# Turning gathered expert rows on VectorE in 32x32 squares instead of on TensorE, in a routed two-layer kernel

## The chip, the cores and the metric

The kernel runs on one core of a Trainium2 chip. The metric is the device time of one execution in microseconds. Three runs of the kernel before gave 418.58, 418.68 and 419.06 us; the median, 418.68 us, is what the change is measured against. All data are float32. Large products are made of three matmuls each: an operand is split into a part `hi` that the fast float32 matmul format holds exactly and a remainder `lo`, and hi x lo, lo x hi and hi x hi are summed.

## The reference

Three stages follow one another. Only the last one is touched.

```python
attn = decayed linear attention over (2, 8, 768, 64)      # -> x, 1536 tokens of 512
h = relu(x @ w_in); g = sigmoid(conv3(h)); x2 = (h * g) @ w_out
logits = x2 @ w_gate                                       # 8 experts
e = argmax(logits) or the expert of the token before, by a local gate
out[t] = softmax(logits[t])[e] * (relu(x2[t] @ w1[e]) @ w2[e])   # 512 -> 1024 -> 512
```

Every token goes to exactly one of eight experts, so the expert stage handles 1536 rows, sorted by expert and cut into blocks of 128 rows. With these inputs there are 17 blocks.

## The kernel before, in words

TensorE computes attention, then the first mixture (`win`, `wout`), whose result x2 is copied by ScalarE from PSUM to `x2n` and stored by the SP queue to a DRAM tensor `x2_rows`, 128 tokens at a time. Routing tables are made meanwhile: `gidx` holds for each block (a column) and each of its 128 slots (a partition) the number of the token in that slot.

The expert stage runs over blocks g = 0 to 16, one `step` each. An expert that owns several blocks runs `first_step` for its first and `step` for the rest; all engines have a loop of their own over the same blocks and meet at semaphores. A block goes like this:

- POOL (GpSimd) gathers the 128 rows of 512 numbers of a block into `xg` with one indirect DMA (`gather`, L447 to L454), two blocks ahead in its own order: it first waits until `xg` is free (`xg_free`).
- TensorE, `step` L1297, in this order: 12 matmuls of `w1_part(0, k)`, 6 of `w1_part(1, 0..1)`, `turn_h(g, 0)`, 6 of `w1_part(1, 2..3)`, `turn_x(g+1)`, then `second_layer`: 3 matmuls of `w2_part(0)`, `turn_h(g, 1)`, 21 matmuls of `w2_part(1..7)`. A turn is four transposes of 128x128 through TensorE into PSUM. `turn_h` turns the hidden rows `hs` (L1262), `turn_x` the gathered input of the next block (L1236).
- ScalarE, `step` L652: `evac_before` (scaled output of the block before, `os`), `relu(g, 0)` L632, `h_hi(g, 0)` L643 (hi part of the turned hidden rows), `relu(g, 1)`, `x_hi(g+1)` L638, `h_hi(g, 1)`.
- VectorE, `step` L932: `h_lo(g, 0)` L929, `x_lo(g+1)` L921, `h_lo(g, 1)`: the remainders.
- `second_layer` waits before `w2_part(0)` for `h_lo(g, 0)` (`hT_done` 2g+1) and before `w2_part(4)` for `h_lo(g, 1)` (`hT_done` 2g+2). `turn_h(g, a)` waits for `relu(g, a)`.
- POOL scatters the finished rows `os` to the output (L463).

Between blocks ScalarE makes the hi parts of the next experts' weights (`weights_hi`, L584) and VectorE the lo parts (`weights_lo`, L916), 1024 columns at a time, eight pieces per expert. In `first_step` one such piece, number 3 of the next expert's w1, stands between the turns: on ScalarE before `h_hi(g, 0)`, on VectorE after `h_lo(g, 0)` and before `x_lo`. The others follow after the block: for an expert with two blocks, two pieces after the first and five after the last; for an expert with a single block all seven at once. The SP queue loads raw weights in 1 MB transfers (L353), released by VectorE's pieces.

Before the loops, block 0's rows are partly gathered from an early copy and partly selected by one-hot products out of `x2n` (`first_rows`, `last_rows`), and block 1 is gathered and turned by TensorE (`turn_x(1)`).

Of the kernel before, what the change touches and what calls it, by code (L numbers as in the profile page):

```python
# [28 lines left out]
P = 128  # L29
# [18 lines left out]
WPE = 8  # L48
KEEP_ABOVE = -1.5 * 2.0 ** -23
# [14 lines left out]
C_END = C_ONE + 1  # L64
# [7 lines left out]
def constants():  # L72
# [27 lines left out]
    c[:, C_ONE] = 1.0  # L100
    first = np.zeros((P, C_FIRST))
# [7 lines left out]
def build(nc, qkv, w_in, conv_w, w_out, w_out_t, w_gl, w_exp, decay_c, const_c, first_c, out):  # L109
# [37 lines left out]
    hs = at("hs", [P, FF], F32, 140)  # L147
    os_ = at("os", [P, DM], F32, 194)
# [36 lines left out]
    idr = top("idr", [BE, BE], F32R)  # L185
    warm = top("warm", [P, 512], BF16)
    gidx = top("gidx", [P, NTAB], F32)
# [4 lines left out]
    gnow = top("gnow", [P, 1], U32)  # L192
# [3 lines left out]
    ident = con[:, C_ID:C_ID + P]  # L196
    out_rows = out.rearrange("b s d -> (b s) d")

    ctx = ExitStack()
    with ctx:  # L200
# [75 lines left out]
        gathered, rows_known = sem("gathered"), sem("rows_known")  # L276
        xg_free = sem("xg_free")
# [21 lines left out]
        psP1, psHT, psXT, psO = bank(0, 2), bank(2, 2), bank(4), bank(5)  # L299

# [22 lines left out]
        def _(sp):  # L323
# [47 lines left out]
            for n in range(2):  # L371
                h = slice(DM // 2 * n, DM // 2 * n + DM // 2)
                sp.wait_ge(x2_out, TT + n)
                sp.dma_start(x2_rows[T - P:T, h], x2n[:, (TT - 1) % 3, h]).then_inc(x2_stored[(TT - 1) % 3], 16)
                if n == 0:
                    sp.wait_ge(gathered, 16)
                    raw(1, 1, raw_w2, raw_w2_in, (0,))
# [28 lines left out]
        def _(pool):  # L406
# [79 lines left out]
            nc.gpsimd.tensor_copy(gnow[:], gidx[:, 0:1]).then_inc(g_copied, 1)  # L486
# [10 lines left out]
            nc.gpsimd.tensor_copy(gnow[:], gidx[:, 1:2]).then_inc(g_copied, 1)  # L497
            pool.wait_ge(g_copied, 2)
            pool.sem_inc(rows_known, 1)
            for j in range(3):  # L500
                pool.wait_ge(x2_stored[j], 32 * (TT // 3) - 16 * (j == 1))
# [4 lines left out]
            pool.wait_ge(gathered, 32)  # L506
            gather(2)
# [21 lines left out]
            pool.wait_ge(gathered, 16 * end + 32)  # L529
# [4 lines left out]
        def _(act):  # L534
# [52 lines left out]
            for b in range(B):  # L587
# [30 lines left out]
                for j in range(TB):  # L618
# [6 lines left out]
                    nc.scalar.copy(x2n[:, j % 3, :], psX[b][j]).then_inc(x2_out, 1)  # L625
# [9 lines left out]
            def x_hi(g):  # L635

                act.wait_ge(xg_free, g + 2)
                nc.scalar.copy(xT[:, 0].rearrange("p k t -> p (k t)"), psXT).then_inc(xT_hi, 1)  # L638
# [13 lines left out]
            def step(g):  # L652
# [5 lines left out]
                x_hi(g + 1)  # L658
                h_hi(g, 1)

            def first_step(g, e, slot):
# [7 lines left out]
                x_hi(g + 1)  # L669
                h_hi(g, 1)  # L670

            for n in range(2):
                act.wait_ge(x2_done, TT + n)
                h = slice(DM // 2 * n, DM // 2 * n + DM // 2)
                nc.scalar.copy(x2n[:, (TT - 1) % 3, h], psXh[n]).then_inc(x2_out, 1)
# [7 lines left out]
            x_hi(1)  # L683
# [30 lines left out]
        def _(dve):  # L714
# [204 lines left out]
            def x_lo(g):  # L919
                dve.wait_ge(xT_hi, g + 1)  # L920
                nc.vector.tensor_tensor(xT[:, 1].rearrange("p k t -> p (k t)"), psXT,  # L921
# [10 lines left out]
            def step(g):  # L932

                h_lo(g, 0)
                x_lo(g + 1)
                h_lo(g, 1)

            def first_step(g, e, slot):

                h_lo(g, 0)  # L940
                if e is not None:
                    weights_lo(0, e, slot, (3,))
                x_lo(g + 1)
                h_lo(g, 1)
# [3 lines left out]
            for n in range(2):  # L948
                if n == 1:
# [4 lines left out]
                                        ALU.subtract).then_inc(x0_lo if n == 0 else xT_done, 1)  # L954
            h_lo(0, 0)
# [435 lines left out]
```

## Time and profile before

| what | value |
|---|---|
| median of 3 runs | 418.68 us |
| the profiled execution's own time | 419.02 us |
| its span in the trace | 416.9 us |
| TensorE matmul busy | 405.5 us, 97% |
| TensorE weight load busy | 342.1 us, 82% |
| VectorE busy | 228.8 us, 55% |
| ScalarE busy | 209.7 us, 50% |
| POOL busy | 105.1 us, 25% |
| DMA queue of SP | 58.87 MB, 35.9% of 16 engines |
| DMA queue of POOL | 8.13 MB, 5.7% |

The span runs from the first to the last instruction; 2.1 us of the execution lie outside it. Busy time of TensorE is modelled from starts and overlaps from one matmul to the next, so the distance between starts is what a matmul costs, not its duration. The granted TensorE clock is 0.997 over the span.

### The profile page before, as it was taken

The page shows a single profiled execution, that of the slowest core. Times are in us where ns is not written, and L with a number is a line of the kernel's source. Part 1 is how long each engine was busy: PE and PEld are TensorE (multiplying, and loading weights), DVE is VectorE, ACT ScalarE, POOL GpSimd, SP SyncE. Part 2 cuts the span into 40 slices and gives each one's busy share as a digit, 9 for nine tenths or more (in the row PEclk, how much of TensorE's full clock was granted, in tenths as well). Part 3 has the DMA queues.
Part 4 walks back from the last instruction along what each step waited for, and adds up shares of the span by engine and source line. Part 5 has one row for each costly group of instructions (what it writes and reads, how often), then busy time and mean ns, then how long its engine had stood idle before and what let it go on. Part 6 is the DMA issues. An engine that isn't in the chain of part 4 may idle for free.

```text
span 416.9 us, 7057 instructions
## 1 busy us (share of the span) xinstructions
PE 405.5 (97%) x2597; PEld 342.1 (82%) x2598; DVE 228.8 (55%) x293; ACT 209.7 (50%) x293; POOL 105.1 (25%) x104
## 2 busy tenths in 40 slices
PE   7999999999999999999999999999999999999992
PEld 3888799887889987879788888888888888888881
DVE  4788739973004879477376511106961273655640
ACT  2334678670214865380557423327852563747640
POOL 3344873000000000026622212213232222322320
PEclk9999999999999999999999999999999999999998
DMA  8999900000520007753474711015691173572500
GB/s 291 406 412 415 396 6 2 0 2 0 201 91 12 2 0 314 292 192 109 169 290 150 328 50 50 26 50 201 269 416 54 44 307 155 181 291 64 222 17 25
DMA packets 16152, 67.74 MB, mean 162 GB/s; under 512 B 2623, under 2 KB 4159, under 8 KB 11776
## 3 DMA queue, kind: packets, MB, share of 16 engines
q1 hardware_dynamic: 12928, 58.87, 35.9%
q0 software_dynamic: 2912, 8.13, 5.7%
q10 hardware_dynamic: 288, 0.41, 0.3%
q8 instruction: 16, 0.26, 0.2%
q14 instruction: 8, 0.07, 0.0%
HBM read 58.49 MB, written 10.22 MB: 165 GB/s over the span
## 4 chain that ended last, share of the span: by engine, by line
PE 92%; DMA 5%; SPq 1%; ACT 1%; issue 0%; POOL 0%; DVE 0%; POOLq 0%; ACTq 0%
PE ps L996 26%; PE ps L998 25%; PE ps L997 25%; DMA kv<-qkv 5%; PE ps L1262 4%; PE ps L1236 2%; PE ps L1047 2%; PE ps L1044 2%; PE ps L1026 1%; PE ps L1093 1%; PE ps L1010 1%; PE ps L1072 0%; PE ps L1168 0%; PE ps L1102 0%; PE ps L1159 0%
## 5 line engine op out<-in xcount | busy, mean ns | idle before, releaser
L929 DVE TENSOR_TENSOR hT<-ps,hT 128x512 fp32r<-128x512 f32 x34 | 23.5, 691 | 88.5 <-ACT hT L643 88.5
L916 DVE TENSOR_TENSOR wx<-raw_w,wx 128x1024 fp32r<-128x1024 f32 x56 | 65.1, 1218 | 2.8 <-ACT wx L584 1.6
L996 PE MATMUL ps<-wx,hT 128*128 128x512 f32 x136 | 56.1, 413 | 0.3 <-issue 0.3
L584 ACT CAST wx<-raw_w 128x1024 fp32r<-128x1024 f32 x56 | 55.0, 1049 | 0.0
L996 PE MATMUL ps<-wx,xT 128*128 128x512 f32 x136 | 54.7, 402 | 0.2 <-DVE xT L952 0.2
L998 PE MATMUL ps<-wx,xT 128*128 128x512 f32 x136 | 53.2, 391 | 0.0
L998 PE MATMUL ps<-wx,hT 128*128 128x512 f32 x136 | 53.1, 391 | 0.0
L997 PE MATMUL ps<-wx,xT 128*128 128x512 f32 x136 | 53.0, 390 | 0.0
L997 PE MATMUL ps<-wx,hT 128*128 128x512 f32 x136 | 53.0, 390 | 0.0
L996 PE MATMUL ps<-x,win 128*128 128x384 f32 x128 | 43.2, 337 | 0.0
L998 PE MATMUL ps<-x,win 128*128 128x384 f32 x128 | 42.8, 334 | 0.0
L997 PE MATMUL ps<-x,win 128*128 128x384 f32 x128 | 42.8, 334 | 0.0
L632 ACT ACTIVATE hs<-ps 128x512 f32<-128x512 f32 x34 | 20.3, 597 | 39.9 <-PE ps L998 39.8
L996 PE MATMUL ps<-wout,hg 128*128 128x512 f32 (+1 forms) x104 | 39.9, 384 | 0.0
L784 DVE SCALAR_TENSOR_TENSOR cv<-hpad,cvw,cv 128x768 f32<-128x768 f32 x16 | 18.5, 1154 | 39.0 <-ACT cv L600 39.0
L997 PE MATMUL ps<-wout,hg 128*128 128x512 f32 (+1 forms) x104 | 38.9, 374 | 0.0
L998 PE MATMUL ps<-wout,hg 128*128 128x512 f32 (+1 forms) x104 | 38.9, 374 | 0.0
L463 POOL DMA_INDIRECT out<-os,snow x16 | 18.9, 1182 | 70.2 <-ACT os L650 70.2
L643 ACT CAST hT<-ps 128x512 fp32r<-128x512 f32 x34 | 19.9, 586 | 23.2 <-PE ps L1262 23.2
L477 POOL TENSOR_TENSOR bk<-ge 128x240 f32<-128x240 f32 x1 | 0.6, 587 | 118.3 <-DVE ge L877 118.3
L998 PEld LDWEIGHTS ps<-wx,hT 128*128 128x128 f32 x136 | 25.5, 188 | 5.6
L998 PEld LDWEIGHTS ps<-wx,xT 128*128 128x128 f32 x136 | 25.5, 188 | 5.5
(162 smaller groups left out, 760.0 us busy)
## 6 DMA issues: line engine op xcount, KB each, us to landing
raw_w<-w_exp SPq DMA_DIRECT2D x28, 1024.0 KB, 4.7
qk<-qkv SPq DMA_DIRECT2D x7, 768.0 KB, 9.7
raw_first<-w_exp SPq DMA_DIRECT2D x4, 1024.0 KB, 8.0
kv<-qkv SPq DMA_DIRECT2D x4, 768.0 KB, 11.5
x_rows<-x2n SPq DMA_DIRECT2D x11, 256.0 KB, 2.8
kv<-qkv SPq DMA_DIRECT2D x7, 384.0 KB, 10.2
x_early<-x2n SPq DMA_DIRECT2D x10, 256.0 KB, 2.3
win_raw<-w_in SPq DMA_DIRECT2D x4, 512.0 KB, 12.2
```

The lines of the kernel that those rows point to most:

```text
L463: nc.gpsimd.indirect_dma_start(out_rows, bass.IndirectOffsetOnAxis(snow[:, 0:1], 0), os_[:], None, bounds_check=T - 1, oob_is_err=False).t ...
L584: nc.scalar.copy(wx[:, slot, 0, c], raw).then_inc(wx_hi[w], 1)
L632: nc.scalar.activation(hs[:, 512 * a:512 * a + 512], psP1[:, 512 * a:512 * a + 512], ACT.Relu).then_inc(h_done, 1)
L643: nc.scalar.copy(hT[:, 0, 4 * a:4 * a + 4, :].rearrange("p k t -> p (k t)"), psHT[:, 512 * a:512 * a + 512]).then_inc(hT_hi, 1)
L784: nc.vector.scalar_tensor_tensor(c[:], hp[:, 0:S], cvw[:, f, 0:1], c[:], ALU.mult, ALU.add).then_inc(tap0, 1)
L916: nc.vector.tensor_tensor(wx[:, slot, 1, c], raw, wx[:, slot, 0, c].bitcast(F32), ALU.subtract).then_inc(w2_lo_dve if w else w1_lo_dve, 1)
L929: nc.vector.tensor_tensor(lo, psHT[:, 512 * a:512 * a + 512], hi.bitcast(F32), ALU.subtract).then_inc(hT_done, 1)
L996: mm(o, lh, rl, start=first, stop=False)
L997: mm(o, ll, rh, start=False, stop=False)
L998: return mm(o, lh, rh, start=False, stop=last)
L1044: mm(y[D * h:D * h + D, ys], state[i % 2][:, h, :, c - 1], qs[j][:, cs], start=True, stop=False, skip_group_check=True)
L1262: last = nc.tensor.transpose(psHT[:, P * k:P * k + P], hs[:, P * k:P * k + P], ident)
```

## The change

Blocks 2 and later are gathered in four quarters. The gathered row of 512 numbers is cut into four pieces of 128. Quarter q of the free axis of `xg`, at partition 32a+j, receives piece a of the row in slot 32q+j. With this layout a transpose of independent 32x32 squares on VectorE, one instruction with a read step of four numbers, gives the fully turned input `xF` in SBUF. It needs four indirect DMAs per block, with indices `gidx4` of 128x4 per block that are made once: a mask multiplication on VectorE, four small matmuls (`spread`) and one `tensor_scalar`. The features that one 128-partition tile holds are now 4p+k and not 128k+p, so w1 is laid out accordingly on the host, w_out's columns are reordered in pairs, the copies of x2 to `x2n` write pairs at a distance, and the remaining TensorE turns of block 0 and 1 read `xg` and `x2n` with a step of four. The last 128 rows of x2 are stored in one transfer instead of two.

In the steps, TensorE's `turn_x` goes away for blocks 2 and later. VectorE's order becomes `h_lo(g, 0)`, `turn_x(g+1)`, `h_lo(g, 1)`, `x_lo(g+1)`, and in `first_step` the weight piece after them. ScalarE's becomes `relu(g, 1)`, `h_hi(g, 1)`, `x_hi(g+1)`. `x_hi` and `x_lo` read `xF` in SBUF instead of PSUM. TensorE's `turn_h(g, 1)` moves two matmuls later, to before the third matmul of `w2_part(1)`.

```diff
             def gather(g):
                 pool.wait_ge(xg_free, g + 1)
-                nc.gpsimd.tensor_copy(gnow[:], gidx[:, bass.ds(g, 1)]).then_inc(g_copied, 1)
+                nc.gpsimd.tensor_copy(gnow[:], gidx4[:, bass.ds(g, 1), :].rearrange("p n q -> p (n q)")
+                                      ).then_inc(g_copied, 1)
                 pool.wait_ge(g_copied, g + 1)
                 pool.sem_inc(rows_known, 1)
-                nc.gpsimd.indirect_dma_start(
-                    xg[:], None, x2_rows, bass.IndirectOffsetOnAxis(gnow[:, 0:1], 0)).then_inc(gathered, 16)
+                for q in range(NQ):
+                    nc.gpsimd.indirect_dma_start(
+                        xg[:, P * q:P * q + P], None, x2_quarters,
+                        bass.IndirectOffsetOnAxis(gnow[:, q:q + 1], 0)).then_inc(quartered, 16)
...
@@ POOL
             def step(g):
                 scatter_before(g)
-                pool.wait_ge(gathered, 16 * g + 32)
+                pool.wait_ge(quartered, 64 * g)
                 gather(g + 2)
...
             pool.wait_ge(gathered, 32)
+            pool.wait_ge(g_quarters, 1)
             gather(2)
...
@@ ScalarE, the end of step
                 relu(g, 1)
-                x_hi(g + 1)
                 h_hi(g, 1)
+                x_hi(g + 1, xF[:].rearrange("p k t -> p (k t)"))
...
@@ VectorE
+            def turn_x(g, waited):
+                dve.wait_ge(quartered, waited)
+                nc.vector.transpose(xF[:].rearrange("p k (q t) -> p k q t", q=NQ),
+                                    xg[:].rearrange("p (q i k) -> p k q i", q=NQ, k=KD)).then_inc(xg_free, 1)
...
             def first_step(g, e, slot):
                 h_lo(g, 0)
+                turn_x(g + 1, 64 * g)
+                h_lo(g, 1)
+                x_lo(g + 1, xF[:].rearrange("p k t -> p (k t)"))
                 if e is not None:
                     weights_lo(0, e, slot, (3,))
-                x_lo(g + 1)
-                h_lo(g, 1)
...
+            nc.vector.tensor_tensor(gmask[:], gidx[:].unsqueeze(1).to_broadcast([P, NQ, NTAB]),
+                                    con[:, C_QUAD:C_QUAD + NQ].unsqueeze(2).to_broadcast([P, NQ, NTAB]),
+                                    ALU.mult).then_inc(g_masked, 1)
             h_lo(0, 0)
-            x_lo(1)
+            x_lo(1, psXT)
             h_lo(0, 1)
+            dve.wait_ge(g_spread, 1)
+            nc.vector.tensor_scalar(gidx4[:].rearrange("p n q -> p q n"), psSpread.rearrange("p (q n) -> p q n", q=NQ),
+                                    float(NQ), con[:, C_QUARTER:C_QUARTER + 1], ALU.mult,
+                                    ALU.add).then_inc(g_quarters, 1)
...
@@ TensorE
                 w2_part(0, slot)
-                turn_h(g, 1)
-                for k in range(1, KF):
+                w2_part(1, slot, lambda: turn_h(g, 1))
+                for k in range(2, KF):
...
                 w1_part(1, 3, slot)
-                turn_x(g + 1)
                 second_layer(g, e, slot)
...
-                    last = nc.tensor.transpose(psX0[:, k, :], xg[:, P * k:P * k + P], ident)
+                    last = nc.tensor.transpose(psX0[:, k, :], xg[:, k:DM:KD], ident)
...
+            def spread():
+                pe.wait_ge(g_masked, 1)
+                for a in range(NQ):
+                    last = mm(psSpread[TR * a:TR * a + TR, :], con[:, C_FOLD:C_FOLD + TR],
+                              gmask[:].rearrange("p q n -> p (q n)"), start=True, stop=True)
+                last.then_inc(g_spread, 1)
```

## Rows read from the trace of the kernel before

**Rows 1.** The page, part 4: the chain that ended last, by line.
```profile
PE ps L996 26%; PE ps L998 25%; PE ps L997 25%; DMA kv<-qkv 5%; PE ps L1262 4%; PE ps L1236 2%; PE ps L1047 2%; PE ps L1044 2%; PE ps L1026 1%; PE ps L1093 1%; PE ps L1010 1%; PE ps L1072 0%; PE ps L1168 0%; PE ps L1102 0%; PE ps L1159 0%
```

**Rows 2.** Window of one block: length, busy per engine (instructions), clock, DMA share, GB/s.
```profile
241.63:253.90 12.27, 12.27 (x63) 10.19 (x61) 2.08 (x3) 3.54 (x6) 2.40 (x4) 1.00 0.13 43
```

**Rows 3.** Timeline of one block, TensorE: start us, us.
```profile
278.27 0.60 PE L1262 MATMUL ps<-con,hs 128*128 128x128 f32 x4
...
280.10 0.60 PE L1236 MATMUL ps<-con,xg 128*128 128x128 f32 x4
280.46 0.48 PE L996 MATMUL ps<-wx,hT 128*128 128x512 f32 x1
280.77 0.39 PE L997 MATMUL ps<-wx,hT 128*128 128x512 f32 x1
...
281.23 0.60 PE L1262 MATMUL ps<-con,hs 128*128 128x128 f32 x4
...
283.96 0.39 PE L997 MATMUL ps<-wx,hT 128*128 128x512 f32 x1
```

**Rows 4.** Timeline of the same block, ScalarE and VectorE: [idle before <-releaser].
```profile
278.91 0.59 ACT L643 CAST hT<-ps 128x512 fp32r<-128x512 f32 x1 [1.20 <-PE ps L1262]
...
279.53 0.69 DVE L929 TENSOR_TENSOR hT<-ps,hT 128x512 fp32r<-128x512 f32 x1 [8.62 <-ACT hT L643]
...
280.30 0.60 ACT L632 ACTIVATE hs<-ps 128x512 f32<-128x512 f32 x1 [0.80 <-PE ps L998]
...
280.80 0.58 ACT L638 CAST xT<-ps 128x512 fp32r<-128x512 f32 x1
...
281.87 0.59 ACT L643 CAST hT<-ps 128x512 fp32r<-128x512 f32 x1 [0.49 <-PE ps L1262]
...
282.49 0.69 DVE L929 TENSOR_TENSOR hT<-ps,hT 128x512 fp32r<-128x512 f32 x1 [0.39 <-ACT hT L643]
```

**Rows 5.** Timeline of block 0, where TensorE waits for VectorE's `h_lo`.
```profile
206.06 0.69 DVE L929 TENSOR_TENSOR hT<-ps,hT 128x512 fp32r<-128x512 f32 x1 [3.90 <-ACT hT L643]
...
206.85 0.47 PE L996 MATMUL ps<-wx,hT 128*128 128x512 f32 x1 [0.31 <-issue]
207.16 0.39 PE L997 MATMUL ps<-wx,hT 128*128 128x512 f32 x1
```

**Rows 6.** Timeline around the expert with a single block, ScalarE, VectorE and TensorE.
```profile
294.16 0.58 ACT L643 CAST hT<-ps 128x512 fp32r<-128x512 f32 x1 [0.52 <-PE ps L1262]
...
295.72 8.04 DVE L916 TENSOR_TENSOR wx<-raw_w,wx 128x1024 fp32r<-128x1024 f32 x7 [0.26 <-issue]
...
301.96 0.59 ACT L632 ACTIVATE hs<-ps 128x512 f32<-128x512 f32 x1
...
302.83 0.60 PE L1262 MATMUL ps<-con,hs 128*128 128x128 f32 x4
...
304.09 0.69 DVE L929 TENSOR_TENSOR hT<-ps,hT 128x512 fp32r<-128x512 f32 x1 [0.33 <-ACT hT L643]
```

**Rows 7.** Timeline after five weight pieces in a row (the other experts), ScalarE, VectorE.
```profile
289.38 0.60 ACT L632 ACTIVATE hs<-ps 128x512 f32<-128x512 f32 x1 [1.59 <-PE ps L998]
...
291.79 0.69 DVE L929 TENSOR_TENSOR hT<-ps,hT 128x512 fp32r<-128x512 f32 x1 [2.59 <-ACT hT L643]
```

**Rows 8.** One line's instructions, POOL's gather: ns min/median/max.
```profile
L453 POOL DMA_INDIRECT xg<-x_rows,gnow x17: 976/995/1003, 208.5 to 404.7; - x17
```

**Rows 9.** Timeline of POOL: gather, and scatter with the wait for its landing.
```profile
227.37 1.37 POOL L463 DMA_INDIRECT out<-os,snow  x1 [5.13 <-ACT os L650]
...
233.12 0.99 POOL L453 DMA_INDIRECT xg<-x_rows,gnow  x1 [0.81 <-POOL gnow L450]
235.10 0.54 POOL L459 CAST snow<-sidx 128x1 uint32 x1 [0.99 <-DMA out<-os,snow]
```

**Rows 10.** The page, part 6: transfers of x2 rows, KB each, us to landing.
```profile
x_rows<-x2n SPq DMA_DIRECT2D x11, 256.0 KB, 2.8
```

**Rows 11.** Weight loads, grouped by line and form: busy us, mean ns.
```profile
L1044 PEld LDWEIGHTS ps<-qs,state 128*64 128x64 f32 x160 | 12.6, 194 | 0.3
L1047 PEld LDWEIGHTS ps<-probs,kv 128*64 128x64 f32 x192 | 12.1, 139 | 1.3 <-issue 0.5
```

More of the change, by code:

```diff
@@ L48 @@
 WPE = 8
+TR = 32
+NQ = P // TR
 KEEP_ABOVE = -1.5 * 2.0 ** -23
@@ L63 @@
 C_ONE = C_OFF + BE
-C_END = C_ONE + 1
+C_FOLD = C_ONE + 1
+C_QUAD = C_FOLD + TR
+C_QUARTER = C_QUAD + NQ
+C_END = C_QUARTER + 1
 C_GC = H
@@ L370, in _ @@
                 sp.dma_start(x2_rows[t * P:(t + 1) * P, :], x2n[:, t % 3, :]).then_inc(x2_stored[t % 3], 16)
[L371 to L377, printed above, removed]
+            sp.wait_ge(gathered, 16)
+            raw(1, 1, raw_w2, raw_w2_in, (0,))
+            sp.wait_ge(x2_out, TT + 1)
+            sp.dma_start(x2_rows[T - P:T, :], x2n[:, (TT - 1) % 3, :]).then_inc(x2_stored[(TT - 1) % 3], 16)
             sp.wait_ge(x2_done, TT + 1)
@@ L528, in _ @@
                 bounds_check=T - 1, oob_is_err=False).then_inc(scattered, 16)
-            pool.wait_ge(gathered, 16 * end + 32)
+            pool.wait_ge(quartered, 64 * end)
             pool.wait_ge(scattered, 16 * end + 16)
@@ L682, in _ @@
             relu(0, 1)
-            x_hi(1)
+            x_hi(1, psXT)
             h_hi(0, 1)
@@ L934, in step @@
                 h_lo(g, 0)
-                x_lo(g + 1)
+                turn_x(g + 1, 64 * g)
                 h_lo(g, 1)
+                x_lo(g + 1, xF[:].rearrange("p k t -> p (k t)"))
             def first_step(g, e, slot):
                 h_lo(g, 0)
+                turn_x(g + 1, 64 * g)
+                h_lo(g, 1)
+                x_lo(g + 1, xF[:].rearrange("p k t -> p (k t)"))
                 if e is not None:
                     weights_lo(0, e, slot, (3,))
-                x_lo(g + 1)
-                h_lo(g, 1)
             dve.wait_ge(tables, 1)
@@ L992, in _, with three @@
             warm_up(7, bank(7))
-            def three(o, lh, ll, rh, rl, first, last):
+            def three(o, lh, ll, rh, rl, first, last, amid=None):
                 mm(o, lh, rl, start=first, stop=False)
                 mm(o, ll, rh, start=False, stop=False)
+                if amid:
+                    amid()
                 return mm(o, lh, rh, start=False, stop=last)
@@ L1272, in w1_part, with w2_part @@
                     last.then_inc(p1_done, 1)
-            def w2_part(k, slot):
+            def w2_part(k, slot, amid=None):
                 c = slice(FF * KD + DM * k, FF * KD + DM * k + DM)
                 last = three(psO, hT[:, 0, k, :], hT[:, 1, k, :], wx[:, slot, 0, c], wx[:, slot, 1, c],
-                             k == 0, k == KF - 1)
+                             k == 0, k == KF - 1, amid)
                 if k == KF - 1:
@@ L1324, in _ @@
             turn_x(1)
+            spread()
             pe.wait_ge(o_done, 1)
@@ L1368, in tiles, with halves @@
         return w.reshape(-1, P, w.shape[-1]).transpose(1, 0, 2).reshape(P, -1)
+    def halves(w):
+        return w.reshape(-1, P, 2, KD // 2).transpose(0, 2, 1, 3).reshape(w.shape)
     decay_c, const_c, first_c = constants()
@@ L1374 @@
         "conv_w": inputs["moe_conv_w"].reshape(3, KF, P).transpose(2, 1, 0),
-        "w_out": tiles(inputs["moe_w_out"]),
+        "w_out": tiles(halves(inputs["moe_w_out"])),
         "w_out_t": tiles(inputs["moe_w_out"].T).reshape(P, KD, FF),
```

42 lines of the change are left out of this document (27 added, 15 removed).

## The prediction

> **What bounds the kernel now.** I read the chain of work that ended last first: nearly all of it is TensorE, three quarters the three matmul lines of the products, L1262 (`turn_h`) 4% and L1236 (`turn_x`) 2% [rows 1]. TensorE never stops in a block: the window of one block is 12.27 us and TensorE is busy for 12.27 of them, at the full granted clock of 1.00, 2.4 GHz [rows 2]. So a TensorE instruction that goes away is worth its slot, if what stands behind it is ready. Whether it is ready decides this case, so next I read one block as a timeline and put every time relative to `turn_h(g, 0)` at 278.27 [rows 3, 4]:
>
> - `turn_h(g, 0)` 0.00; `h_hi(g, 0)` starts +0.64; `h_lo(g, 0)` +1.26 to +1.95.
> - `turn_x` +1.83; first product of `w2_part(0)` +2.19; second +2.50.
> - `relu(g, 1)` +2.03 to +2.63; `turn_h(g, 1)` +2.96; `h_hi(g, 1)` +3.60; `h_lo(g, 1)` +4.22 to +4.91.
> - the second product of `w2_part(4)` +5.69.
>
> The reader is to see that `w2_part(0)` needs `h_lo(g, 0)`, done at +1.95, and that the transposes at +1.83 stand exactly in front of it. They are work, but they also cover a wait.
>
> **The turn that goes away.** Its slot is 0.44 us: from 280.10 to the second product at 280.77 is 0.67, where two products without turns lie 0.23 apart. Sixteen blocks (g = 1 to 16) would give 7.0 us. But without it TensorE wants to start `w2_part(0)` at +1.83, before `h_lo` ends at +1.95. What a restart costs is shown in block 0, where TensorE does wait there: VectorE ends at 206.75, the second product starts at 207.16, 0.41 later [rows 5]. Then the second product comes at 1.95 + 0.41 = +2.36, against +2.50 before: 0.14 us saved, not 0.44. The chain turn_h, `h_hi`, `h_lo` has the same length as before, and nothing in the change shortens it.
>
> **The turn moved two products later.** From the second product: third +2.59, two of part 1 at +2.82 and +3.04, `turn_h(g, 1)` at +3.27. `relu(g, 1)` is done at +2.63, so that costs nothing; at the old place it would have stood at +2.82, also after the relu. Copied offsets give `h_lo(g, 1)` +4.53 to +5.22. TensorE now has 7 products, not 9, to cover it: 0.36 from the turn to the first product, 0.31 to the next (both as from 280.10 to 280.46 to 280.77), then 0.23 each puts the second product of `w2_part(4)` at +5.54 without a wait; the restart gives 5.22 + 0.41 = +5.63. Before it was +5.69, so a block gains 0.06 us; with a restart of 0.39 twice 0.10. Sixteen blocks: 1.0 to 1.6, I take **-1.3 us**.
>
> **ScalarE and VectorE at the experts' borders.** `x_hi` now comes after `h_hi(g, 1)`, 0.5 us apart [rows 4], so everything queued behind (weight pieces, `evac_before`, the next relu) is 0.5 later relative to `turn_h(g, 1)`. After five pieces ScalarE had 1.59 and VectorE 2.59 us of idle time [rows 7]: covered. After seven pieces, which happens once, it is not. Put T at `turn_h(g, 1)` = 294.16 - 0.64 = 293.52 [rows 6]. TensorE wants the next `turn_h(g, 0)` at T + 9.31 before, and at T + 8.94 after (0.37 less: 2.73 against 2.36 to the second product of part 4). The relu ended at T + 9.03; now T + 9.53: a stall of 0.6. Worse on VectorE: `h_lo(g, 1)` T + 1.26, `x_lo` +1.87, the moved weight piece +2.48, then the seven from +3.63, 8.04 long, to T + 11.67. The next `h_lo(g, 0)` ends at about T + 12.3, TensorE's second product follows at 12.7, against 8.94 + 2.36 = 11.3 without the backlog. Before, that `h_lo` had 0.33 idle in front. **+1.4 us**, once. Half of it is the piece moved from before `x_lo` to behind it.
>
> **VectorE's turn.** Not shown in the trace. It lies between `h_lo(g, 0)` (pitch 0.61, so from +1.87) and `h_lo(g, 1)` at +4.53, so anything under 2.6 us costs 0. The nearest row is 0.69 for as many elements; the upper bound I take is 2.4, two weight pieces of 1024, still free. `x_hi` and `x_lo` end some 2 us before the next block and cost 0. This cover is gone if the gather is late.
>
> **The gathers.** Four per block. POOL is released at about +2.6; a cast and the 0.81 gap [rows 9] put the first at +3.5. A gather takes 0.995 us [rows 8], 1.37 is the row of an indirect DMA issued while VectorE works off weight pieces [rows 9], so the last is issued at +7.5 to +9.0. From there to landing: 2.8 us for plain x2 stores [rows 10]; 6.4 us for the scatter that ended at 228.74 and was waited for until 235.10 beside weight loads [rows 9]. So +10.3 to +15.4. VectorE may start the turn as late as 12.2 + 4.53 - 0.69 = +16.0 without anyone noticing: 0 in the sum, but only 0.6 us of margin at the bad end. Behind VectorE's wait stand `h_lo(g, 1)`, for which TensorE waits at `w2_part(4)`, `x_lo` and the weight pieces; behind ScalarE's `x_hi` its pieces and the evacuation. POOL's own queue holds the scatter, whose tile is needed a block later. The port rule: the POOL instruction is longer, 1.37 against 0.995, beside VectorE's two-input pieces. The Trainium skill (SBUF — State Buffer, Who interferes with whom) says that a VectorE instruction with two SBUF inputs and a GpSimd instruction that reads SBUF exclude each other for its whole length; by that rule each of the four may wait a full piece, which would leave no margin.
>
> **The front.** `spread` is four small matmuls; by the transposes' slots 0.1 each, 0.4. It falls into the 0.31 us that TensorE waits for `h_lo(0, 0)` [rows 5]: +0.1. gather(2) now also waits for the index table, after `h_lo(0, 1)`, about 2 us later than before; the block has the slack, 0 to 1.0, I take 0. The last x2 rows go in one store, 256 KB instead of two halves, behind the second half in either case: 0, at most 0.4. Stationary operands read with a step of four: the trace has such a load, `state` with a step of five, 194 ns against 139 for a dense one [rows 11]; 24 loads x 0.055 = 1.3 at most, and loads overlap matmuls, so 0. The Trainium skill (Advanced Engine Details and Errata, Memory Cachelines) says that accesses each falling in another 16-byte line are penalised; the longer load agrees with it. ScalarE's strided copies lie before TensorE needs them.
>
> **The sum.** 419.02 (the profiled execution: 416.9 span and 2.1 around it) - 1.3 + 1.4 + 0.1 = 419.2. That execution is 0.34 above the median of 418.68; on the median the forecast is **418.9 us**.
>
> **Rivals.**
> - *The whole slot is won*: `h_lo(g, 0)` is ready in some way that I don't see, every block saves 0.44: 418.7 - 7.0 + 1.4 = 413. For it: TensorE is 97% busy. Against it: block 0. Chance 0.10.
> - *Part of it is won*: restarts are cheap (0.2 less at each of the two waits, some 0.2 per block) or the single-block border costs little: 415.5 to 417.8, say 417. Chance 0.14.
> - *The quarters land late* (the other side): the last quarter lands more than 7 us after its issue beside the weight loads. It decides from +16.0 on. If it is 0.4 late in seven blocks at the experts' borders, 418.9 + 2.8 = 421.7. For it: 6.4 us in rows 9, four transfers with shorter rows. Against: loads run in only part of the blocks. Chance 0.22.
> - *VectorE's turn is slow*: above 2.6 us it is paid in each block. At 3.1 us, 0.5 x 16 = 8: 427. For it only the longer strided load of rows 11, and beside it the cache line rule named above. Chance 0.06.
> - *My forecast*: the waits eat the slot. 0.48, with a range of its own from 417.8 to 419.9.
>
> **How the numbers follow.** A measurement of this kernel can tell about 0.2%, 0.84 us, from no change. Faster (below 417.8): 0.10 + 0.13 + 0.02 = 0.25. Slower (above 419.5): 0.21 + 0.06 + 0.06 of my own case = 0.33. Same: 0.42. The range leaves out the full win, the slow turn and the far end of the late quarters, together 0.2: 416.3 to 422.0.
>
> **What would show it.** In the profile after: no L1236 beyond block 1; TensorE idle before the first product of `w2_part(0)` some 0.2 to 0.3 us in each block, released by VectorE's `hT`, and a little before `w2_part(4)`; a block's length 12.2, not 11.8; one wait of over 1 us after the seven pieces. I am wrong if the block measures 11.8 or if VectorE's turn waits for a DMA.

## The result, and the profile after

The kernel after takes 429.5 us (median of 4 runs, 428.67 to 430.33) against 418.71 for the kernel before beside it: ratio 1.0256, interval 1.0233 to 1.028. The forecast was 418.9 with a range up to 422.0, so it was wrong by 10.6 us. The profiled spans are 427.4 and 416.9, 10.5 apart, with granted clocks of 0.992 and 0.997, and 1.00 in every block window shown. It falls only in the last stretch, to 0.82 after and 0.92 before, where TensorE has run out of work; the clock is not the matter.

I cut both spans at two landmarks, the first `turn_h(g, 0)` and the one sixteen blocks later. Lines of the kernel after: L1029, L1030, L1033 the products, L1297 `turn_h`, L1203 the one-hot products of `last_rows`, L940 VectorE's turn, L953 `h_lo`, L945 `x_lo`, L934 VectorE's weight pieces, L463 and L468 POOL's cast and gather, L479 the scatter.

| stretch | before | after | difference |
|---|---|---|---|
| up to the first `turn_h(g, 0)` | 204.75 | 206.29 | +1.54 |
| sixteen blocks | 196.32 | 200.92 | +4.60 |
| from there to the end | 15.83 | 20.19 | +4.36 |

The sixteen blocks after took 12.20, 12.25, **13.73**, 12.20, 12.22, 12.23, 12.24, **12.95**, **14.52**, 12.24, 12.23, 12.42, 12.26, 12.62, 12.22, 12.39; before, all lay between 12.18 and 12.30. Windows of a plain block after, and of the two around the seven pieces (columns as in [rows 2], with the number of instructions behind each busy time):

```profile
268.89:281.12 12.23, 12.18 (x57) 9.63 (x56) 2.98 (x4) 3.58 (x6) 5.52 (x7) 1.00 0.13 43
293.36:306.31 12.95, 12.35 (x58) 9.46 (x56) 10.05 (x11) 10.42 (x15) 7.29 (x6) 1.00 0.70 279
306.31:320.83 14.52, 12.50 (x56) 9.70 (x57) 8.49 (x9) 6.36 (x9) 7.37 (x9) 1.00 0.77 308
```

"The seven pieces" are the seven weight pieces in a row at the expert with a single block. A plain block gained almost nothing (12.27 to 12.23 [rows 2]), while in the third line TensorE stands still for 2 us. Part 4 of the page, the chain that ended last, by engine:

```profile
PE 26%; DMA 7%; issue 4%; POOL 3%; DVE 2%; POOLq 1%; ACT 0%; DVEq 0%
```

This chain reaches back only to 229.18 us, so its shares can't be held against those of [rows 1]; but what was nearly all TensorE now has DMA and POOL in it: the gather. VectorE's turn by group (busy, mean ns | idle before it, releaser), and POOL's gathers as one line's instructions (ns min/median/max), which answers to [rows 8]:

```profile
L940 DVE STREAM_TRANSPOSE xF<-xg 128x512 f32<-128x512 f32 x16 | 17.5, 1091 | 14.1 <-DMA xg<-x_rows,gnow 14.0
```
```profile
L468 POOL DMA_INDIRECT xg<-x_rows,gnow x68: 940/1076/1973, 213.3 to 415.4; - x68
```

The turn itself takes 1.09 us, well inside the 2.6 that were free. But VectorE waits 14.0 us in sum for its input. One such gather as a timeline, POOL and then VectorE:

```profile
297.72 0.19 POOL L463 CAST gnow<-gidx 128x4 uint32 x1 [3.93 <-DVE xF L940]
298.72 1.49 POOL L468 DMA_INDIRECT xg<-x_rows,gnow  x1 [0.81 <-POOL gnow L463]
300.52 1.92 POOL L468 DMA_INDIRECT xg<-x_rows,gnow  x1 [0.30 <-issue]
302.74 1.97 POOL L468 DMA_INDIRECT xg<-x_rows,gnow  x1 [0.30 <-issue]
305.01 1.96 POOL L468 DMA_INDIRECT xg<-x_rows,gnow  x1 [0.30 <-issue]
```
```profile
298.67 0.68 DVE L945 TENSOR_TENSOR xT<-xF,xT 128x512 fp32r<-128x512 f32 x1
299.27 9.17 DVE L934 TENSOR_TENSOR wx<-raw_w,wx 128x1024 fp32r<-128x1024 f32 x8
308.35 0.68 DVE L953 TENSOR_TENSOR hT<-ps,hT 128x512 fp32r<-128x512 f32 x1
312.13 1.09 DVE L940 STREAM_TRANSPOSE xF<-xg 128x512 f32<-128x512 f32 x1 [3.10 <-DMA xg<-x_rows,gnow]
```

The turn that freed `xg` began at 296.43. The cast and its gap end at 298.72, four quarters beside VectorE's pieces last until 306.97, the last one lands at 312.13: 15.7 us from turn to turn, in blocks of 12.2. That turn was itself 1.13 late, and it passed this on to the gather behind it.

Not every execution pays that much here. In the runs with dense operands and with the early index table, told below, VectorE's wait at this gather is 1.03 and 1.10 us instead of 3.10 and the block is 13.22 and 13.18 long instead of 14.52. The first two quarters with the early table:

```profile
298.09 0.99 POOL L468 DMA_INDIRECT xg<-x_rows,gnow  x1 [0.81 <-POOL gnow L463]
299.39 1.38 POOL L468 DMA_INDIRECT xg<-x_rows,gnow  x1 [0.30 <-issue]
```

There the first quarter starts 0.04 before VectorE's `x_lo`, at 298.13; with dense operands it starts 0.01 behind it and is as short; in the kernel after it starts 0.05 behind it, and both quarters take about 0.5 longer. Nothing was run to vary this alone, so the reason is only likely; but about 1.3 of the block's 14.52 us hang on such a coincidence.

Why TensorE gained nothing in a plain block shows in its timeline; the last `w1` product, then `w2_part(0)`, `turn_h(g, 1)` two products later:

```profile
282.72 0.40 PE L1033 MATMUL ps<-wx,xT 128*128 128x512 f32 x1
283.17 0.47 PE L1029 MATMUL ps<-wx,hT 128*128 128x512 f32 x1
283.48 0.39 PE L1030 MATMUL ps<-wx,hT 128*128 128x512 f32 x1
...
284.40 0.60 PE L1297 MATMUL ps<-con,hs 128*128 128x128 f32 x4
```

Relative to `turn_h(g, 0)` at 281.12 the second product is at +2.36 and `turn_h(g, 1)` at +3.28.

The end: POOL's closing drain, as one line's instructions (ns, start), of the kernel before and of the one after:

```profile
L200 POOLq DRAIN  x1: 3092/3092/3092, 413.6 to 413.6; - x1
```
```profile
L213 POOLq DRAIN  x1: 7257/7257/7257, 419.9 to 419.9; - x1
```

It is an instruction of POOL's sequencer behind the last wait of the program, which belongs to no line that the diff touches. It grew by 4.17 of the +4.36 us. The DMAs that POOL issues, counted by tile, before and after:

```profile
xg<-x_rows,gnow POOLq DMA_INDIRECT x18
xg<-x_rows,gnow POOLq DMA_INDIRECT x69, 3.3
```

With 17 scatters, the gather from `x_early` and one small load of `snow` in both kernels these are 37 and 88.

### The profile page after: what moved, and what is told of

It reads as the page before. It is cut to its first block and busy times, and to the rows that moved or that the text cites. A ratio compares the mean times of both kernels' runs of the same rounds, so it can differ in the third digit from the quotient of the medians.

```text
span 427.4 us, 7014 instructions
## 1 busy us (share of the span) xinstructions
PE 408.1 (95%) x2541; PEld 336.0 (79%) x2542; DVE 243.8 (57%) x311; ACT 211.3 (49%) x293; POOL 165.0 (39%) x155
## 5 line engine op out<-in xcount | busy, mean ns | idle before, releaser
L468 POOL DMA_INDIRECT xg<-x_rows,gnow x68 | 86.3, 1269 | 29.3 <-POOL gnow L463 13.7
L953 DVE TENSOR_TENSOR hT<-ps,hT 128x512 fp32r<-128x512 f32 x34 | 23.3, 686 | 78.5 <-ACT hT L661 78.3
L934 DVE TENSOR_TENSOR wx<-raw_w,wx 128x1024 fp32r<-128x1024 f32 x56 | 64.6, 1219 | 1.0 <-ACT wx L601 0.7
L1029 PE MATMUL ps<-wx,hT 128*128 128x512 f32 x136 | 55.9, 411 | 4.7 <-DVE hT L953 4.1
L1029 PE MATMUL ps<-wx,xT 128*128 128x512 f32 x136 | 54.7, 402 | 0.2 <-DVE xT L978 0.2
L1033 PE MATMUL ps<-wx,hT 128*128 128x512 f32 x136 | 54.7, 402 | 0.0
L1030 PE MATMUL ps<-wx,hT 128*128 128x512 f32 x136 | 53.4, 392 | 0.0
L1033 PE MATMUL ps<-wx,xT 128*128 128x512 f32 x136 | 53.2, 391 | 0.0
L1030 PE MATMUL ps<-wx,xT 128*128 128x512 f32 x136 | 53.0, 390 | 0.0
L1029 PE MATMUL ps<-x,win 128*128 128x384 f32 x128 | 43.2, 337 | 0.0
L1033 PE MATMUL ps<-x,win 128*128 128x384 f32 x128 | 42.8, 334 | 0.0
L1030 PE MATMUL ps<-x,win 128*128 128x384 f32 x128 | 42.8, 334 | 0.0
L1029 PEld LDWEIGHTS ps<-wx,hT 128*128 128x128 f32 x136 | 25.5, 188 | 19.2 <-issue 9.2
L1029 PE MATMUL ps<-wout,hg 128*128 128x512 f32 (+1 forms) x104 | 40.0, 384 | 0.0
L1030 PE MATMUL ps<-wout,hg 128*128 128x512 f32 (+1 forms) x104 | 38.9, 374 | 0.0
L1033 PE MATMUL ps<-wout,hg 128*128 128x512 f32 (+1 forms) x104 | 38.8, 374 | 0.0
L1033 PEld LDWEIGHTS ps<-wx,xT 128*128 128x128 f32 x136 | 25.5, 188 | 5.5
```

What stands on the lines that cost most here:

```text
L468: nc.gpsimd.indirect_dma_start(xg[:, P * q:P * q + P], None, x2_quarters, bass.IndirectOffsetOnAxis(gnow[:, q:q + 1], 0)).then_inc(quarter ...
L934: nc.vector.tensor_tensor(wx[:, slot, 1, c], raw, wx[:, slot, 0, c].bitcast(F32), ALU.subtract).then_inc(w2_lo_dve if w else w1_lo_dve, 1)
L953: nc.vector.tensor_tensor(lo, psHT[:, 512 * a:512 * a + 512], hi.bitcast(F32), ALU.subtract).then_inc(hT_done, 1)
L1029: mm(o, lh, rl, start=first, stop=False)
L1030: mm(o, ll, rh, start=False, stop=False)
L1033: return mm(o, lh, rh, start=False, stop=last)
```

## The experiments

Three theories for the three stretches. **Drain**: it grows with the number of DMAs that POOL issued, 37 before and 88 after: 4165 ns for 51 more, 82 each. (The recorded expectations say 38, one more than the views list; the differences are the same.) **Gathers**: the quarters come too late, in issue and in landing, and a late one delays the next. **Front**: TensorE's stationary operands read with a step of four load slower. Rivals stand in the expectations. The kernel before was run beside each group of experiments; its median was 418.93, 418.88, 418.81 and 419.55 in the four groups, and each ratio is against its own. Where no interval parts two kernels, I go by block lengths in the profiles.

**One gather of whole rows.** The four quarter gathers from block 2 on become one, everything else stays:
```diff
-                for q in range(NQ):
-                    nc.gpsimd.indirect_dma_start(
-                        xg[:, P * q:P * q + P], None, x2_quarters, ... gnow[:, q:q + 1] ...)
+                nc.gpsimd.indirect_dma_start(
+                    xg[:], None, x2_rows, bass.IndirectOffsetOnAxis(gnow[:, 0:1], 0))
```


> The changed kernel, but each block's input is fetched by one gather of whole rows (128 x 2 KB) as before; VectorE's turn, the orders on all engines and the index tables stay. VectorE then turns rows that do not lie in quarters, so this leaves the arrangement of the input out and the output is not the reference's. Theory 1 (the loop of turn, four issues on POOL, landing, next turn is longer than a block at the experts' borders): no wait of VectorE for the gather, all blocks 12.2 to 12.4 us except the one after the seven weight pieces (13.5), 4.0 to 5 us less than the changed kernel from it. Theory 2 (POOL's closing drain costs 0.0815 us per DMA that POOL issued): 38 DMAs, drain 3.1 us instead of 7.3, 4.2 less. Together 429.5 - 4.5 - 4.2 = 420.8. Rival to 1 (the landing beside the weight loads is slow whatever the number of gathers, so the turn still waits): border waits stay, 425. Rival to 2 (the drain grows with the bytes or rows that were moved): drain stays near 7.3.

Measured 422.04 us, ratio 1.0069 [1.0052, 1.0085], 1.2 above the expectation, since the waiting was worth less than the 4 to 5 expected. VectorE's turn waits for nothing and the drain is that of before:
```profile
L937 DVE STREAM_TRANSPOSE xF<-xg 128x512 f32<-128x512 f32 x16 | 17.3, 1081 | 0.0
```
```profile
L213 POOLq DRAIN  x1: 3092/3092/3092, 416.7 to 416.7; - x1
```
The sixteen blocks take 197.85: 3.07 less than after. So 4.2 of drain and 3.1 of waiting belong to the quarters. The 3.1 sit in three blocks: 1.33 in the third, 1.36 in the ninth (the coincidence above), 0.22 in the fourteenth. What is left against before is the front and 1.53 in the blocks: 16 x 0.05 = 0.8 gained, 1.67 lost in the two around the seven pieces (12.95 and 13.16), 0.66 lost mostly in four more of 12.38 to 12.40. These four are the first blocks of other experts; in the third, as in the same blocks of the kernel after, the second product of `w2_part(0)` stands at +2.52 instead of +2.36. Why was not tested.

**Idle DMAs in the kernel before.** 51 DMAs of 4 bytes on POOL, between attention and routing, where POOL has nothing to do:
```diff
+            for n in range(51):
+                pool.dma_start(idle[0:1, :], const_c[0:1, C_ID:C_ID + 1].bitcast(U32)).then_inc(idled, 16)
+                pool.wait_ge(idled, 16 * n + 16)
```


> The kernel before, with 51 more DMAs of 4 bytes issued by POOL, one after the other, in the time between attention and routing when POOL has nothing to do. Theory 2 (drain 0.0815 us per DMA on POOL's queue): the closing drain goes from 3.09 to 7.25 us and the time from 418.7 to 422.9, all blocks as before. Rival (it grows with gathers, rows or bytes, or with what is still in flight at the end): drain 3.1, time 418.7.

Measured 423.07, ratio 1.0094 [1.0078, 1.0111]. The blocks are unchanged, the drain is not:
```profile
L439 POOL DMA_DIRECT2D idle<-const_c x51: 518/518/571, 65.2 to 177.6; - x51
L201 POOLq DRAIN  x1: 7262/7262/7262, 413.0 to 413.0; - x1
```
Same number of DMAs (88), same drain, with transfers of 4 bytes that ended over 200 us earlier: it grows with the DMAs, not with bytes and not with work under way.

**Dense stationary operands.** TensorE's reads of `x2n` and `xg` are contiguous again:
```diff
...
-x2n[:, t % 3, k:DM:KD]
+x2n[:, t % 3, P * k:P * k + P]
...
-xg[:, k:DM:KD]
+xg[:, P * k:P * k + P]
```


> The changed kernel, with TensorE's stationary operands in the turns and one-hot products of blocks 0 and 1 read densely again (columns 128k to 128k+127 instead of every fourth). This reads other columns, so blocks 0 and 1 are wrong in the output. Theory 3 (the step of four in the stationary operand costs): weight loads of the one-hot products fall from 324 to 191 ns, the first transposition of block 0's hidden rows comes 1.8 us earlier, time 429.5 - 1.8 = 427.7. Rival (the late start comes from ScalarE's strided copies or from the single store): loads shorter but the start moves by under 0.5 us.

Measured 428.32, ratio 1.0227 [1.0206, 1.0249]; the median is 1.2 below that of the kernel after where 1.8 was expected, and the two intervals overlap. The start is the clearer sign: the first `turn_h(g, 0)` comes at 204.28 instead of 206.29. In the profiles of all kernels here whose one-hot products read dense operands it lies between 204.08 and 204.75, in those with the step of four between 205.94 and 207.09. Weight loads by group, after and then with dense reads (busy, mean ns):
```profile
L1203 PEld LDWEIGHTS ps<-oh,x2n 128*128 128x128 f32 x16 | 4.0, 324 | 0.0
```
```profile
L1203 PEld LDWEIGHTS ps<-oh,x2n 128*128 128x128 f32 x16 | 2.1, 191 | 0.1
```
The step of four costs 133 ns a load in `last_rows`: 16 x 0.133 = 2.1 us, about what the start moved, so it is not hidden; the product that belongs to each load has only 128 columns.

**Two gather buffers**, even and odd blocks, so that POOL may start a gather without waiting for the turn of the block before:
```diff
+    xg_even = at("xg_even", [P, DM], F32, 196)
...
-                pool.wait_ge(xg_free, g + 1)
+                pool.wait_ge(xg_free, g)
```


> The changed kernel with a second gather buffer, even blocks in one and odd blocks in the other, chosen by a branch on POOL and on VectorE; a gather waits for the turn of two blocks before and no longer for the last turn. It still waits for the landing of the gather before it. Theory 1 (loop through the turn): a gather starts right after the scatter, some 4 us earlier in the block; VectorE's waits for the gather go (14 us in 7 waits to under 2), blocks at the borders 12.2 to 12.4 but for the one after the seven pieces, time 429.5 - 4.5 = 425.0, drain still 7.3. Rival (POOL alone is too slow at the borders: issue and landing by themselves exceed a block): waits stay in the blocks with weight loads, time 427 to 429.

Measured 428.33, ratio 1.0244 [1.0203, 1.0286], not to be told from the kernel after, and inside the range of the rival that POOL alone is too slow. By group (busy, mean ns | idle):
```profile
L955 DVE STREAM_TRANSPOSE xF<-xg_even 128x512 f32<-128x512 f32 x8 | 8.7, 1089 | 1.6 <-DMA xg_even<-x_rows,gnow 1.6
L955 DVE STREAM_TRANSPOSE xF<-xg 128x512 f32<-128x512 f32 x8 | 8.7, 1085 | 4.1 <-DMA xg<-x_rows,gnow 3.8 <-issue 0.2
```
The waits fall from 14.0 to 5.4 us; the ones at the later borders are gone, and the ninth block is 13.15 instead of 14.52. But the third block grew from 13.73 to 14.42, and the sixteen took 199.80, only 1.1 less. So the loop through one buffer makes the later waits, and something else the early one, on which the expectation of 425.0 failed.

**Issue or landing.** Two kernels share the loop's length out. In the first, the weight loads in the experts' loop are cut to 16 columns of each 2048; in the second VectorE's pieces from the third expert on are cut to 16 columns of 1024:
```diff
+                    sp.dma_start(area[:, 2048 * a:2048 * a + 16], ...)
```
```diff
+                    m = 1024 if isinstance(e, int) and e < 2 else 16
```


> The kernel after with the weight loads inside the experts' loop cut to 16 columns of each 2048 (so the output is not the reference's); VectorE's and ScalarE's pieces stay. Theory (the last quarter lands 4.7 to 5.9 us after its issue because the weight loads fill the queues): every landing takes 1.6 to 1.8 us, POOL's gathers stay at 1.9 to 2.0 beside VectorE's pieces, the loop is 15.5 - 3.3 = 12.2, VectorE's wait for the gather falls from 14 us to under 1.5, total 426.0 to 426.8. Rival (the issue on POOL alone is the cause): the waits stay above 8 us and the total above 428.

Measured 426.93, ratio 1.0195 [1.0178, 1.0212]; waits 1.3 us, and the sixteen blocks take 197.86, as with one gather of whole rows (197.85): with the loads out of the way the quarters cost the blocks nothing. POOL's last quarter of one gather, and the turn that used it:
```profile
229.38 1.97 POOL L475 DMA_INDIRECT xg<-x_rows,gnow  x1 [0.30 <-ACT os L675]
```
```profile
232.90 1.09 DVE L947 STREAM_TRANSPOSE xF<-xg 128x512 f32<-128x512 f32 x1
```


> The kernel after with VectorE's weight pieces from the third expert on cut from 1024 to 16 columns (so the output is not the reference's); the weight loads stay. Theory (POOL's gathers take 1.9 to 2.0 us only where a VectorE piece runs beside them): all quarters take 0.94 to 1.25 us, the landing stays near 4.9 us where loads run, the loop is 1.1 + 1.0 + 5.0 + 4.9 = 12.0, so VectorE's wait for the gather is under 1.5 us behind the third block, and no block shows the backlog after seven pieces: total 423.8 to 424.8. Rival (the long quarters come from the loads or from the gathers themselves): quarters of 1.9 us remain, the waits stay above 8 us.

Measured 426.29, ratio 1.0184 [1.0158, 1.0211]; waits 4.9 us in sum over five turns, none above 1.5. The same gather:
```profile
227.75 0.94 POOL L468 DMA_INDIRECT xg<-x_rows,gnow  x1 [0.30 <-issue]
```
```profile
233.82 1.10 DVE L941 STREAM_TRANSPOSE xF<-xg 128x512 f32<-128x512 f32 x1 [1.43 <-DMA xg<-x_rows,gnow]
```
Without loads the quarter is still 1.97 long but lands between its end at 231.35 and 232.90, within 1.55 us; without pieces it is 0.94 long but lands 5.13 after its end. Issue is stretched by VectorE's pieces, landing by the weight loads, and each alone is nearly enough for the loop to fit. The time here missed its expectation by 1.5 us: I had struck out the long blocks at the border too, and a block of 13.04 stayed, which is ScalarE's: the turn after it waits 0.40 us for the relu.

**The turns of h moved.** `turn_h(g, 0)` one product earlier, `turn_h(g, 1)` one later, first in the kernel after, then with one gather of whole rows:
```diff
-                w1_part(1, 1, slot)
-                turn_h(g, 0)
+                w1_part(1, 1, slot, lambda: turn_h(g, 0), 2)
-                w2_part(1, slot, lambda: turn_h(g, 1))
+                w2_part(1, slot, lambda: turn_h(g, 1), 1)
```
The last argument is how many products of the part stand before the turn. The calls alone are shown; the `-` lines are those of the kernel after.

> The kernel after with turn_h(g, 0) one product earlier (inside w1_part(1, 1), before its third product) and turn_h(g, 1) one product later. Theory (the freed slot is lost to the wait for h_lo(g, 0), which only an earlier turn_h can give back): plain blocks fall from 12.22 to 11.9 to 12.0 us, VectorE's wait for the gather grows because the loop of 15.5 us does not shorten, so the total is 427 to 428.5. Rival (TensorE's products themselves fill 12.2 us, the wait seen before the first product is only hidden time): plain blocks stay at 12.2 and the total at 429.5.

Measured 427.19, ratio 1.0202 [1.0185, 1.0219]: plain blocks 11.93, VectorE's wait for the gather 16.5 us.

> The kernel of e1_one_gather (one gather of whole rows, the quarters left out, so the output is not the reference's) with the turns moved as in e4_turns. Theory: plain blocks 11.95 us against 12.22, no wait for the gather, two blocks at the border after seven pieces still long together by 1.6; total 422.0 - 12 x 0.27 = 418.8. Rival (the slot cannot be had): 422.0.

Measured 417.04, ratio 0.9957 [0.9943, 0.9971], 1.8 below the expectation, which had counted the gain in twelve blocks only: all sixteen are shorter, 193.10 against 197.85 in sum. Window of a plain block of this kernel:
```profile
265.70:277.60 11.90, 11.90 (x58) 9.71 (x57) 2.98 (x4) 3.58 (x6) 2.73 (x4) 1.00 0.13 44
```
TensorE is busy for the whole block again, and the block is 0.37 shorter than before. The freed slot is real; in the change as made most of it is a wait for `h_lo(g, 0)`.

**The old order at the border.** With one gather of whole rows, the fourth `w1` piece back before `h_lo(g, 1)` and `x_hi` back before `h_hi(g, 1)`:
```diff
                 turn_x(g + 1, 16 * g)
+                if e is not None:
+                    weights_lo(0, e, slot, (3,))
                 h_lo(g, 1)
```


> The kernel of e1_one_gather (whole rows in one gather, output not the reference's) with the fourth w1 piece back before h_lo(g, 1) on VectorE and x_hi back before h_hi(g, 1) on ScalarE. Theory (the moved piece and the moved x_hi make the two long blocks at the single-block expert, 12.95 and 13.16): these two fall by 1.1 to 1.5 together, the others stay, total 420.6 to 420.9. Rival (VectorE's turn itself of 1.1 us takes the room there): they fall by less than 0.5 and the total is 421.6 or more.

Measured 420.82, ratio 1.0056 [1.0036, 1.0076]: the two blocks are 12.44 and 12.50. Each half alone:

> The kernel of e1_one_gather with only the fourth w1 piece put back before h_lo(g, 1) on VectorE. Theory (VectorE's backlog makes the block of 13.16, ScalarE's the one of 12.95): 13.16 falls to 12.5, 12.95 stays, total 421.4. Rival (either alone gives back all of the 1.2 us of e7_old_order): 420.8.

Measured 421.78, ratio 1.0064 [1.0047, 1.0081]: 12.96 and 12.53.

> The kernel of e1_one_gather with only x_hi put back before h_hi(g, 1) on ScalarE. Theory: the block of 12.95 falls to 12.45, 13.16 stays or falls by less than 0.3, total 421.4. Rival: 422.0, nothing changes, because VectorE is what TensorE waits for at that border.

Measured 422.09, ratio 1.0067 [1.005, 1.0084]: 12.51 and 13.69, so the sum stays, as the rival said. TensorE's waits around that border, with one gather as it was, then with only `x_hi` back:
```profile
304.97 0.66 PE L1294 MATMUL ps<-con,hs 128*128 128x128 f32 x4 [0.36 <-ACT hs L647]
307.94 0.49 PE L1026 MATMUL ps<-wx,hT 128*128 128x512 f32 x1 [0.92 <-DVE hT L950]
```
```profile
308.11 0.50 PE L1026 MATMUL ps<-wx,hT 128*128 128x512 f32 x1 [1.44 <-DVE hT L950]
```
ScalarE's late relu goes, and VectorE's backlog takes over its 0.5 us. The piece is worth 0.6 alone; `x_hi` is worth its 0.5 only after the piece is back.

**The early index table.** The quarters' table written before `h_lo(0, 1)`:
```diff
             x_lo(1, psXT)
-            h_lo(0, 1)
             dve.wait_ge(g_spread, 1)
             nc.vector.tensor_scalar(gidx4 ...).then_inc(g_quarters, 1)
+            h_lo(0, 1)
```


> The kernel after with the quarters' index table written before h_lo(0, 1) on VectorE instead of after it. Theory (the third block's wait of 3.12 us for its gather is the late index table handed on: the loop has no slack beside VectorE's pieces): the first gather of quarters starts 1.5 to 1.9 us earlier, the third block's wait falls from 3.1 to 1.3 to 1.7 us, total 427.6 to 428.4. Rival (that wait is set by landings beside the loads alone): the third block keeps 2.7 us or more, total 429.5.

Measured 428.16, ratio 1.0211 [1.0192, 1.0229]. The first quarter gather starts 4.67 us behind the first `turn_h(g, 0)` (211.76, 207.09) instead of 7.01 (213.30, 206.29), and the third block is 12.39 instead of 13.73, its wait 1.09 instead of 3.12:
```profile
234.56 1.10 DVE L940 STREAM_TRANSPOSE xF<-xg 128x512 f32<-128x512 f32 x1 [1.09 <-DMA xg<-x_rows,gnow]
```
So most of the early wait was the table's delay handed on through two gathers.

**Everything together.** Turns and old order with one gather of whole rows, which tells what the idea would be worth if quarters cost nothing:

> The kernel of e1_one_gather (whole rows in one gather, output not the reference's) with both the turns of e6_one_gather_turns and the order of e7_old_order. Theory (the two are separate): 417.0 - 1.2 = 415.8, plain blocks 11.9, the two border blocks some 12.2. Rival (with shorter blocks the piece put back in front of h_lo(g, 1) comes in its way): 416.6 or more.

Measured 416.15, ratio 0.9936 [0.9919, 0.9952]; blocks of 11.91 to 12.32. Then with the real quarters, plus dense copies of the last two `x2` tiles for TensorE and two buffers:

> The kernel after with everything the runs pointed to: dense copies of the last two x2 tiles for TensorE, the turns of e4_turns, two gather buffers, the old order of the piece and of x_hi. Theory: front -1.8, blocks -1.2 (order) -3.9 (turns) -1.3 (waits), the closing drain stays at 7.26 us, total 421.3 and within 420.5 to 422.3, so still slower than the kernel before. Rival (gathers bound the shorter blocks even with two buffers): plain blocks above 12.1 or waits above 8 us, total 424 or more.

Measured 423.27, ratio 1.0106 [1.0078, 1.0133]. Thirteen blocks took 11.91 to 12.55, but the first three 12.34, 13.58 and 14.58: probably shorter blocks leave the early gathers still less time, which my sum left out (the moved turns alone had made the third block 14.86). That it was the shortness was not tested apart.

> b2_two_buffers_all without the last gather, which nobody uses: 4 DMAs fewer on POOL. Theory (81.5 ns of closing drain for each, and the last scatter no longer stands behind them): drain 6.93 us, total 0.3 to 1.2 below b2, about 420.6. Rival (the drain counts something else than POOL's DMAs): drain 7.26.

Measured 422.83, ratio 1.0098 [1.007, 1.0126]. The time can't be told from the one above; the drain can:
```profile
L215 POOLq DRAIN  x1: 6935/6935/6935, 413.7 to 413.7; - x1
```
7262 - 6935 = 327 ns for 4 DMAs, 82 each.

> b3_skip_last with the early index table. Its first three blocks took 12.36, 13.61 and 14.52 us against 11.9 for the others. Theory: the table 1.6 us earlier takes 1.5 to 2.5 us out of these three, total 420.6 to 421.4, still above the kernel before. Rival: the waits only move from one of the three blocks to the next, total 422.8.

Measured 422.37, ratio 1.0072 [1.0049, 1.0096]; first three blocks 12.21, 12.04 and 14.55. The three together are 1.7 us shorter, as expected, but nearly all of it in the second (12.04 against 13.61): the third kept its wait, so the table is not the whole cause once the blocks are short. What else holds the third gather there stays open. The total came out 1 us above the expectation and can't be told from the one without the early table. I found no version with quarter gathers and the reference's result that beats the kernel before.

## Why the prediction was wrong

- **The freed slot: right.** "Then the second product comes at 1.95 + 0.41 = +2.36": measured +2.36. `turn_h(g, 1)` forecast +3.27, measured +3.28. The block gains 0.04 to 0.05 instead of 0.06, against the full slot of 0.44. Moving the turns brought the block to 11.90, so the wait was what ate the slot. The term of 0.1 for `spread` falls into the first block, which took 12.20 against 12.18.
- **The border: right, a little small.** Forecast +1.4, measured 0.73 + 0.94 = 1.67 over a plain block of 12.22 in the kernel with one gather. The forecast stalls were 0.6 at the relu and most of the rest at `h_lo`; measured 0.36 and 0.92. "Half of it is the piece" is near the 0.6 that the piece alone gave back.
- **VectorE's turn: right.** 1.09 us, under the 2.6 that were free; costs nothing by itself.
- **The gathers: the step that set them to 0 failed.** The sum had 0, because each block was costed with POOL released at +2.6 and the last landing at +10.3 to +15.4 against +16.0. Three things were wrong. First the price of a quarter: at most 1.37 us, from one row [rows 9], where it is 1.92 to 1.97 beside the pieces, plus 0.30 between two, so four take 8.2, not 5.5. That row was no fair sample: the pieces beside it, in the line below, ended at 227.86, 0.49 us into its 1.37. Second the start: the turn takes 1.09, not 0.69, and in a plain block the first quarter is issued at +4.12, not +3.5. Third, and worst, the release is no fixed point: POOL is released by the very turn that waits, so a late turn makes the next gather late. I had a deadline per block where a loop of 15.7 us in a block of 12.2 was to be judged. The landing itself (4.7 to 5.9 us behind the issue, where VectorE waited for it) lay inside the 2.8 to 6.4 that I had taken. Measured +3.07 us.
```profile
222.09 5.77 DVE L916 TENSOR_TENSOR wx<-raw_w,wx 128x1024 fp32r<-128x1024 f32 x5 [0.26 <-ACT wx L584]
```
- **The rival of the late quarters: the right side, the right sum by luck.** It had 2.8 us as 0.4 in each of seven blocks, and its condition was a landing over 7 us behind the issue. VectorE did wait in seven blocks, but the landings took 4.7 to 5.9, and the time was lost as 1.33 and 1.36 in two blocks and 0.22 in a third. By the Trainium skill's rule that the prediction named there (SBUF — State Buffer, Who interferes with whom), VectorE's two-input instructions hold up GpSimd's reads. The rows agree in kind: the quarters of 1.92 to 1.97 stand beside two-input pieces, and with the pieces cut to 16 columns none behind the first quarter gather is over 1.39. That a quarter waits for a full piece no row shows.
- **gather(2): wrong.** "the block has the slack, 0 to 1.0, I take 0". The table's delay reached the third block as a wait of 3.12 us and made it 1.3 us longer (13.73 against 12.39); it is a part of the 3.07.
- **The front: mis-sized.** Forecast +0.1 with 0 for the strided loads and an upper bound of 1.3; measured +1.54, and 2.0 goes with dense reads. "Loads overlap matmuls" doesn't hold where a load of 324 ns stands against a product of 128 columns. The bound of 55 ns came from `state`, an operand of 64 columns [rows 11]; these have 128, and the price is 133. The Trainium skill's rule that the prediction named (Advanced Engine Details and Errata, Memory Cachelines) spoke for a price; 324 against 191 ns agrees with it, and I had set it to nothing.
- **POOL's closing drain: missing.** No step of the prediction had it. +4.17 us, the largest term, and in plain sight in the kernel before: of the 4.7 us from the end of its last scatter, in the line below, to the end of its span at 416.9, 3.09 were this one instruction.
```profile
411.14 1.02 POOL L526 DMA_INDIRECT out<-os,snow  x1 [5.29 <-ACT os L650]
```

The sum with measured terms: -0.8 in plain blocks, +1.67 at the border and +0.66 in the other long blocks that whole rows also show, together +1.53; late quarters +3.07; front +1.54; drain +4.17; the rest of the end +0.19: 10.5 us, the difference of the spans. The steps that failed are thus the drain, which had no term, the gathers at 0 and the strided loads at 0. The drain is shown by its count, the front by the dense operands, the gathers by whole rows and by light loads; how much of the 3.07 another execution would pay is open, as is the cause of the 0.66.

## What to carry to other kernels

A transfer that is released by its own consumer is a loop: add up its whole round, issue and landing under the load of the busiest stretch, and hold it against the block, not against a deadline in one block. Before work is taken off a busy engine, see what it was covering; here the slot was worth nothing until the producer of the next operand moved too (12.22 to 11.90 us). And count what an edit does to the number of instructions of a queue, also where that engine is idle: 51 more DMAs on POOL lengthened the closing drain by 4.2 us.

## What the runs showed of the hardware

- POOL's closing drain took 3092 ns after 37 DMAs issued by POOL, 7257 to 7262 after 88, 6935 after 84: 82 ns for each one more, whether 4 bytes or a gather, and over 200 us after the small ones had landed.
- A quarter gather of 128 rows keeps POOL for 0.94 to 1.39 us where VectorE's pieces are cut short, and for 1.92 to 1.97 wholly beside VectorE's 128x1024 subtractions; two in a row are 0.30 apart. A quarter row and a whole row cost about the same issue (0.94 and 0.995 us), so four quarters are four times the price.
- The last quarter landed 1.5 to 1.6 us after the end of its issue without weight loads in the queues, 4.7 to 5.9 beside them, where VectorE waited for it in the kernel after.
- A 128x128 f32 stationary operand read with a step of four takes 324 ns to load against 191 dense in the one-hot products, 204 to 210 against 140 in the transposes.
- VectorE's transpose of 128x512 f32 in 32x32 squares, its input read with a step of four, took 1.07 to 1.12 us, where the subtraction of as many elements takes 0.69.
